# The last 64 rows of a spatial product packed into two matmuls, and three subtractions moved to GpSimd

**Profiler page.** One profiled execution on the slowest core, in us unless ns is written; L12 is line 12 of the kernel. 1 busy time (PEld: TensorE's weight loads), 2 busy tenths in 40 slices (PEclk: granted clock), 3 DMA queues, 4 the chain that ended last, 5 costly groups with the idle time before them and its releaser, 6 DMA issues.

```text
span 821.5 us, 13814 instructions
## 1 busy us (share of the span) xinstructions
PE 809.0 (98%) x5264; PEld 700.9 (85%) x5264; DVE 349.6 (43%) x774; ACT 299.3 (36%) x754; POOL 201.6 (25%) x293
## 2 busy tenths in 40 slices
PE   8989999999999999999999999999999999999998
PEld 6767888778887788879899999999989999999997
DVE  6986746375554855355753132231221313223111
ACT  5886666455554655435541011111111111111110
POOL 4776746332452433314520000000000000000000
PEclk9999999999999999999999999999999999999999
DMA  6453322312213120063440030020002003002001
GB/s 224 143 170 105 91 96 74 124 42 61 73 57 124 47 71 2 26 205 103 153 156 0 1 116 1 1 89 26 0 11 103 0 0 115 0 0 77 1 0 40
DMA packets 37683, 56.06 MB, mean 68 GB/s; under 512 B 2749, under 2 KB 20157, under 8 KB 37630
## 3 DMA queue, kind: packets, MB, share of 16 engines
q1 hardware_dynamic: 37630, 55.34, 20.4%
HBM read 45.90 MB, written 9.44 MB: 67 GB/s over the span
## 4 chain that ended last, share of the span: by engine, by line
PE 92%; DVE 4%; ACT 2%; issue 1%; POOL 0%; ACTq 0%; POOLq 0%; DVEq 0%
PE psum L1097 25%; PE psum L1099 24%; PE psum L1098 24%; PE psum L1018 6%; PE psum L1063 6%; PE psum L1078 3%; PE psum L1083 2%; DVE neg_max L821 1%; ACT probs L632 1%; PE psum L1176 1%; DVE mix_buf L895 1%; PE psum L1145 1%; DVE stats L874 0%; DVE pt L840 0%; DVE vn_r L864 0%
## 5 line engine op out<-in xcount | busy, mean ns | idle before, releaser
L989 DVE SCALAR_TENSOR_TENSOR h_r<-psum,h_r 128x384 fp32r<-128x384 f32 x96 | 53.5, 557 | 286.6 <-ACT h_r L787 286.6
L787 ACT ACTIVATE h_r<-psum 128x384 fp32r<-128x384 f32 x96 | 47.2, 492 | 340.4 <-PE psum L1099 340.4
L1097 PE MATMUL psum<-xn_r,units_r 128*128 128x384 f32 x384 | 129.6, 337 | 0.0
L1099 PE MATMUL psum<-xn_r,units_r 128*128 128x384 f32 x384 | 129.4, 337 | 0.0
L1098 PE MATMUL psum<-xn_r,units_r 128*128 128x384 f32 x384 | 128.9, 336 | 0.0
L541 POOL TENSOR_SCALAR probs<-probs,row_inv 128x512 f32<-128x512 f32 (+4 forms) x160 | 92.7, 596 | 116.6 <-DVE row_inv L834 116.6
L1099 PE MATMUL psum<-units_r,h_r 128*128 128x512 f32 x288 | 113.7, 395 | 0.0
L1098 PE MATMUL psum<-units_r,h_r 128*128 128x512 f32 x288 | 113.5, 394 | 0.0
L1097 PE MATMUL psum<-units_r,h_r 128*128 128x512 f32 x288 | 111.9, 389 | 0.0
L632 ACT ACTIVATE probs<-psum,neg_max 128x512 f32<-128x512 f32 (+4 forms) x160 | 90.0, 568 | 49.6 <-DVE neg_max L821 47.6
L821 DVE TENSOR_REDUCE neg_max<-psum 128x1 f32<-128x512 f32 (+4 forms) x160 | 80.6, 537 | 61.8 <-PE psum L1018 60.7
(11 more groups left out here) (97 smaller groups left out, 1417.5 us busy)
## 6 DMA issues: line engine op xcount, KB each, us to landing
qk_raw<-qk SPq DMA_DIRECT2D x32, 576.0 KB, 4.1
unit_raw<-w_ch SPq DMA_DIRECT2D x32, 256.0 KB, 3.5
y_norm<-y_scratch SPq DMA_DIRECT2D x6, 768.0 KB, 5.8
y_res<-y_scratch SPq DMA_DIRECT2D x6, 768.0 KB, 4.7
out<-y_res SPq DMA_DIRECT2D x18, 256.0 KB, 2.1
v_raw<-vN SPq DMA_DIRECT2D x16, 256.0 KB, 2.8
y_scratch<-mix_buf SPq DMA_DIRECT2D x16, 256.0 KB, 2.0
w_raw<-w_in SPq DMA_DIRECT2D x8, 256.0 KB, 4.6
```

What stands on the lines that cost most here:

```text
L787: act.activation(h_hi[:, f % HR, :], h_bank[:, f % 2, 0:CHUNK], ACT.Relu).then_inc(h_hi_done, 1)
L989: dve.scalar_tensor_tensor(h_lo[:, f % HR, :], h_bank[:, f % 2, 0:CHUNK], 0.0, h_hi[:, f % HR, :].bitcast(F32), ALU.max, ALU.subtract).the ...
L1097: pe.matmul(dst, a_hi, b_hi, start=start, stop=False)
L1099: return pe.matmul(dst, a_lo, b_hi, start=False, stop=stop)
```

**Old kernel.**

- time, median of 3 runs (lowest to highest): 823.44 us (823.16 to 823.51)
- the profiled execution: time, span: 823.54 us, 821.5 us
- TensorE matmul busy (instructions): 809.0 us, 98% (5264)
- TensorE weight load busy: 700.9 us, 85%
- VectorE busy: 349.6 us, 43% (774)
- ScalarE busy: 299.3 us, 36% (754)
- GpSimd busy: 201.6 us, 25% (293)
- chain that ended last: PE 92%, DVE 4%, ACT 2%, issue 1%
- granted TensorE clock: full in all 40 slices

**Task.**

```python
scores = scale * np.matmul(q, k.transpose(0, 1, 3, 2))      # 4 x 8 heads, 576 x 576, masked by blocks of 64
attn = softmax(scores)
x = np.matmul(attn, v)                                      # to 4 x 576 x 512
h = np.maximum(x @ w_in, 0.0)
u, v = h[..., :512], h[..., 512:]
v_n = (v - mean(v)) / np.sqrt(var(v) + 1e-06)
v_s = np.einsum('ts,bsd->btd', w_spatial, v_n) + b_spatial[None, :, None]    # the spatial product
x = (u * v_s) @ w_out
xn = (x - mean(x)) / np.sqrt(var(x) + 1e-06) * g_ln
out = x + np.maximum(xn @ w_ch1, 0.0) @ w_ch2
```

**Patch.** The last piece of the spatial product becomes two matmuls instead of three. `vn_hi` holds the 64 rounded rows in its rows 0 to 63 and their remainders in rows 64 to 127; `ws_hi` holds the rounded weights twice, one copy above the other, so that one matmul of 128 rows makes hi x hi + lo x hi. `vn_lo` holds the rounded rows once more in rows 0 to 63, a row of ones at 64 and at 96, and zeros between; `ws_lo` holds the weights' remainders, and the bias in two parts at rows 64 and 96, so that one matmul of 97 rows makes hi x lo + bias. ScalarE makes one more copy of 64 x 512 per batch, and once a copy of 64 x 576 of the weights; VectorE makes four memsets at the start in place of two, behind a semaphore of their own. The last weight piece is loaded with 128 rows instead of 65. In the first batch the remainders of x for heads 0 to 5 (three of the four subtractions of 128 x 576) are made by GpSimd, behind its normalisations, in the step in which VectorE made them before.

```diff
@@ -41,7 +41,8 @@
     NT = -(-S // P)
     ROWS = [min(P, S - P * t) for t in range(NT)]
     LAST = ROWS[-1]
-    WS_ROWS = ROWS[:-1] + [LAST + 1]
+    B_LO = 3 * P // 4
+    WS_ROWS = ROWS[:-1] + [B_LO + 1]
     HALF = S // 2
     KD = DM // P
     KF = FFH // P
@@ -384,7 +387,8 @@
                 pieces.append((w_in[P * k:P * (k + 1), cols], w_in_hi[:, k, cols], w_in_lo[:, k, cols]))
         for j in range(NT):
             r = WS_ROWS[j]
-            pieces.append((wsT[P * j:P * j + r, :], ws_hi[0:r, j, :], ws_lo[0:r, j, :]))
+            pieces.append((wsT[P * j:P * (j + 1), :], ws_hi[0:r, j, :], ws_lo[0:r, j, :]))
+        WS_TAIL = len(pieces) - 1
         for k in range(KF):
             pieces.append((w_out[P * k:P * (k + 1), :], w_out_hi[:, k, :], w_out_lo[:, k, :]))
         PIECES_PER_HEAD = [1, 1, 0, 1, 0, 1, 0, 2, 2, 3, 2, 2, 2]
@@ -564,8 +568,18 @@
 
             def split_piece(i):
                 pool.wait_ge(w_hi_done, i + 1)
+                if i == WS_TAIL:
+                    pool.tensor_tensor(ws_lo[0:B_LO + 1, NT - 1, :], raw_piece(i)[0:B_LO + 1, :],
+                                       ws_hi[0:B_LO + 1, NT - 1, :].bitcast(F32), ALU.subtract).then_inc(w_lo_done, 1)
+                    return
                 pool.tensor_tensor(pieces[i][2], raw_piece(i), pieces[i][1].bitcast(F32), ALU.subtract
                                    ).then_inc(w_lo_done, 1)
+
+            def split_x(b, k):
+
+                pool.wait_ge(x_hi_done, KD * b + k + 1)
+                pool.tensor_tensor(x_lo[:, k, 0:S], x_acc[:, k, :], x_hi[:, k, 0:S].bitcast(F32), ALU.subtract
+                                   ).then_inc(x_lo_done, 1)
 
             scale_q(0)
             scale_q(1)
@@ -584,6 +598,9 @@
                             normalise(n + 1, t)
                         for i in pieces_at(n - 1):
                             split_piece(i)
+                        for b, k in x_split_at(n - 1, 3):
+                            if b == 0:
+                                split_x(b, k)
                     for b, g in late(n, step, 1):
                         mixer_read(b, g)
                         if kind_of(g)[0] == "s":
@@ -652,6 +669,14 @@
 
             def split_piece(i):
                 act.wait_ge(w_loaded[i % WR], 16 * (i // WR + 1))
+                if i == WS_TAIL:
+                    act.wait_ge(ones_set, 4)
+                    act.activation(ws_hi[0:B_LO, NT - 1, :], raw_piece(i)[0:B_LO, :], ACT.Copy).then_inc(w_hi_done, 1)
+                    return
+                if i == WS_TAIL + 2:
+                    act.wait_ge(w_lo_done, WS_TAIL + 1)
+                    act.activation(ws_hi[LAST:P, NT - 1, :], ws_hi[0:LAST, NT - 1, :].bitcast(F32), ACT.Copy
+                                   ).then_inc(w_twice, 1)
                 act.activation(pieces[i][1], raw_piece(i), ACT.Copy).then_inc(w_hi_done, 1)
 
             def split_x(b, k):
@@ -666,6 +691,8 @@
                 if kind == "v":
                     k, r = NT * b + i, ROWS[i]
                     act.wait_ge(v_norm, k + 1)
+                    if i == NT - 1:
+                        act.activation(vn_lo[0:r, i, :], v_relu[0:r, k % 2, :], ACT.Copy)
                     act.activation(vn_hi[0:r, i, :], v_relu[0:r, k % 2, :], ACT.Copy).then_inc(vn_hi_done, 1)
                 elif kind == "s":
                     k, d = NS * b + i, i % KD
@@ -810,8 +837,11 @@
             dve.memset(m_bank[LAST:P, 1, (NT - 1) * LAST:NT * LAST], 0.0).then_inc(consts_set, 1)
             dve.memset(v_raw[LAST:P, :, NT - 1, :], 0.0).then_inc(consts_set, 1)
 
-            dve.memset(vn_hi[LAST:LAST + 1, NT - 1, :].bitcast(F32), 1.0).then_inc(consts_set, 1)
-            dve.memset(vn_lo[LAST:LAST + 1, NT - 1, :].bitcast(F32), 0.0).then_inc(consts_set, 1)
+            dve.memset(vn_lo[LAST:P, NT - 1, :].bitcast(F32), 0.0).then_inc(ones_set, 1)
+            dve.wait_ge(ones_set, 1)
+            for row in (LAST, B_LO):
+                dve.memset(vn_lo[row:row + 1, NT - 1, :].bitcast(F32), 1.0).then_inc(ones_set, 1)
+            dve.memset(ws_hi[B_LO:P, NT - 1, :].bitcast(F32), 0.0).then_inc(ones_set, 1)
 
             def max_tile(n, t):
                 r, s = parts(t), n % 2
@@ -861,7 +891,8 @@
                 if kind == "v":
                     k, r = NT * b + i, ROWS[i]
                     dve.wait_ge(vn_hi_done, k + 1)
-                    dve.tensor_tensor(vn_lo[0:r, i, :], v_relu[0:r, k % 2, :], vn_hi[0:r, i, :].bitcast(F32),
+                    lo = vn_lo[:, i, :] if i < NT - 1 else vn_hi[LAST:P, i, :]
+                    dve.tensor_tensor(lo, v_relu[0:r, k % 2, :], vn_hi[0:r, i, :].bitcast(F32),
                                       ALU.subtract).then_inc(vn_lo_done, 1)
 
             def mixer_read(b, g):
@@ -915,7 +946,8 @@
                         copy_transposed(n, 3)
                     elif step == 1:
                         for b, k in x_split_at(n - 1, 3):
-                            split_x(b, k)
+                            if b >= 1:
+                                split_x(b, k)
                         if n + 1 < HEADS:
                             invert(n + 1, 0)
                         for b, k in x_split_at(n, 1):
@@ -1121,12 +1153,16 @@
                 elif kind == "s":
                     if i == 0:
                         pe.wait_ge(vn_lo_done, NT * (b + 1))
+                        pe.wait_ge(w_twice, 1)
                     d, h = i % KD, slice(HALF * (i // KD), HALF * (i // KD + 1))
                     c = slice(P * d, P * (d + 1))
-                    for j in range(NT):
-                        r = WS_ROWS[j]
-                        last = three(bank[:, 0:HALF], vn_hi[0:r, j, c], vn_lo[0:r, j, c], ws_hi[0:r, j, h],
-                                     ws_lo[0:r, j, h], j == 0, j == NT - 1)
+                    for j in range(NT - 1):
+                        three(bank[:, 0:HALF], vn_hi[:, j, c], vn_lo[:, j, c], ws_hi[:, j, h], ws_lo[:, j, h],
+                              j == 0, False)
+                    pe.matmul(bank[:, 0:HALF], vn_hi[:, NT - 1, c], ws_hi[:, NT - 1, h], start=False, stop=False)
+                    r = WS_ROWS[NT - 1]
+                    last = pe.matmul(bank[:, 0:HALF], vn_lo[0:r, NT - 1, c], ws_lo[0:r, NT - 1, h],
+                                     start=False, stop=True)
                 else:
                     if i == 0:
                         pe.wait_ge(gate_lo, NS * b + KD)
@@ -1146,7 +1182,7 @@
 
             keep_warm(10)
             pe.wait_ge(masks_set, 5)
-            pe.wait_ge(consts_set, 7)
+            pe.wait_ge(consts_set, 5)
             score_first(0)
             score_second(0)
             keep_warm(6)
@@ -1236,7 +1272,8 @@
         "qk": np.tile(np.concatenate([q.transpose(0, 1, 3, 2), k.transpose(0, 1, 3, 2)], axis=3), (1, 1, 2, 1)),
         "vN": np.ascontiguousarray(v.transpose(0, 2, 1, 3)).reshape(B, S, H * D),
         "w_in": np.ascontiguousarray(moe_w_in),
-        "wsT": np.concatenate([moe_w_spatial.T, moe_b_spatial[None, :]]),
+        "wsT": np.concatenate([moe_w_spatial.T, moe_b_spatial[None, :], np.zeros((31, S), np.float32),
+                               moe_b_spatial[None, :], np.zeros((31, S), np.float32)]),
         "w_out": np.ascontiguousarray(moe_w_out),
         "gT": np.ascontiguousarray(moe2_g_ln.reshape(-1, 128).T),
         "w_ch1": np.ascontiguousarray(moe2_w_ch1),
```

More of the change, by code:

```diff
@@ L180, in transformer_block @@
         masks_set = sem("masks_set")
+        ones_set = sem("ones_set")
         ident_set = sem("ident_set")
@@ L199, in transformer_block @@
         w_lo_done = sem("w_lo_done")
+        w_twice = sem("w_twice")
         grouped = sem("grouped")
```

**Effect.** The edit saved 0.52% of the run time.

The changed kernel takes 818.71 us (median of 4 runs, 818.38 to 820.35); the kernel before takes 823.32 us in the runs beside it. The ratio is 0.9948, with a 95% interval of 0.9936 to 0.9961: 4.6 us, or 0.5%, less. The forecast was 817.8 us, in a range of 815.8 to 820.6 us.

The account below looks back on a forecast made before the run. The prediction took TensorE to bound the kernel where most of the change acts, with the softmax chain still holding it up in heads 1 to 7. Sum: 823.4 - 4.2 - 2.1 + 0.7 = 817.8 us, range 815.8 to 820.6 us.

Parts of the forecast that it names:

- The main cause: Spatial product, 32 groups: TensorE is the bound, so each matmul dropped saves 0.13 us, 4.2 us in all.
- nearly all on the path: 24 groups lie in the attention stage, 8 in the last batch: Spatial product: nearly all of the 32 x 0.13 = 4.2 us saved shortens the kernel, the last batch's groups included.
- The busy share of the last 476 us: End of the kernel: TensorE is busy for 473.20 of 476 us and waits there for almost nothing.
- The moved subtractions: Heads 1 to 7: three remainders moved from VectorE to GpSimd gain 3 x 0.7 = 2.1 us at most.
- The allowance of 0.7 us: Estimated cost of extra ScalarE copies, four memsets at the start and attention waits bared by shorter groups: about 0.7 us.
- The strongest way to the other side: Attention heads: softmax chain sets the pace, saved matmuls return as waits, GpSimd and ScalarE delay it; some 826 us; slower 0.05.

**Why the prediction was right.**

The forecast of 817.8 us was 0.9 us too low, with the direction, the main mechanism and the range right. Its terms, one by one:

- **The main cause: 24 of the 32 matmuls taken away count in full.** The prediction had TensorE as the bound and 0.13 us for each matmul dropped, since it is busy for 89.9 of 90 us in the attention stage. With only the packing, the trace is 3.35 us shorter up to the last batch (308.89 to 305.54 us). With a third matmul put back into just these 24 groups the stretch is 308.97 us again and the kernel took 821.75 us against 818.71. The 128-row piece costs one step of 0.13 us, as forecast. The Trainium skill says the same of weight loads in "TensorE: Matmul & The Clock Gate", section "LDWEIGHTS (loading the stationary operand)", that they go by columns and not by rows used, and the traces agree: 188 ns (median) for 65 and for 128 rows before.
- **The term that failed: "nearly all on the path: 24 groups lie in the attention stage, 8 in the last batch".** The eight of the last batch were counted at 1.06 us, and the stretch that holds them, from the last value group to the second MLP, got 0.25 us longer (44.46 to 44.71 us). Two waits of TensorE took the gain, 1.3 us from start to start. The extra ScalarE copy stands in front of the one that VectorE waits for, which delays the scaling of the first weights of the second MLP on GpSimd and in the end TensorE, by 0.5 us; with the copies in the other order that wait was gone and the stretch was 44.19 us. And VectorE comes too late with the normalisation of the next stage, which costs TensorE 0.8 us; with a third matmul put back into these eight groups that wait was gone, and the stretch grew by only 0.28 us, to 44.99. With the copies reordered and only the statistics of that normalisation moved forward the stretch was 43.85 us, and there the third matmuls cost the full 1.06 us. The busy share of the last 476 us, on which the forecast leaned, is an average over a stretch of 50 us with tight helpers and one of 411 us without. Nor could the kernel before have shown this limit by its waits, for it had none there (all of 473 us busy): what had to be asked is how much later than now each helper may come.
- **The moved subtractions: 2.1 us forecast "at most", 1.55 us found in the first batch.** TensorE stood for 0.72 to 0.76 us before a product with v in three heads; of that 0.1 us was left in each, as forecast. But the two heads between them, which had stood for 0.07 us, then stood for 0.26: 2.38 us of standing became 0.85, which is the step from 39.81 to 38.26 us between the first and the eighth product. GpSimd was not the cause; with its subtractions cut to 32 of 576 columns the distance stayed at 38.23 us. What else holds that head is VectorE's and ScalarE's own chain of maxima and exponentials, by the timeline; no run took that apart.
- **The allowance of 0.7 us** for copies, memsets and bared waits was not worked out from anything that would happen, and that it came within a factor of two is luck. It was too small: the waits bared in the last batch cost 1.3 us. The attention stage lost nothing; there the packing gave 3.35 us where 24 x 0.132 is 3.2. The memsets cost nothing that is seen (17.27 and 17.32 us to the first product).
- **The strongest way to the other side**, that the softmax chain sets the pace of a head and returns the saved matmuls as waits, did not come about in batches with mixer groups, as the run with the 24 matmuls put back shows.

The measured parts, 1.55 + 3.35 - 0.25 = 4.65 us, come near the 4.6 us between the medians, but some of that nearness is chance. The moved subtractions alone measured 2.45 us and not 1.55. In their profile 0.7 us of the difference is the clock of TensorE, which rose to full at 5.12 us instead of 6.72, and this moves from execution to execution; 0.3 us lies outside the span of the instructions, which the time of a run exceeds by 1.8 us in the mean with these subtractions on GpSimd and by 2.1 us without; its cause stays open. How early the clock rose in the runs without a kept trace is not known.

**What to carry to other kernels.**

A matmul taken from a TensorE that never waits was worth its step in the stream here, not its duration (0.13 us, not 0.29 us). Count it stage by stage, and for each stage ask which helper has the least slack, that is, how much earlier TensorE could ask for its result before it had to wait. Where a helper already arrives late, the matmuls ahead of it are free up to the length of that wait, and taking them away gains nothing. A busy share of 100% does not show the slack.

When a change adds a copy, put it behind the one that another engine waits for; here that order alone was worth 0.5 us in the stretch, about half of what eight matmuls cost. Moving work forward can cost more than it gives (a new wait of 1.10 us for one of 0.52 us saved) unless only the part that is late is moved. And where a change is worth 0.5%, compare stretches of the trace before medians: a clock that rises or falls at another moment moved single executions by some 2 us.

**What the runs showed of the hardware.**

TensorE's granted clock fell from 2.4 to 1.2 GHz for some 3.4 us in single executions, while others of the same kernel ran through. In the changed kernel's profile (windows, columns as above):

```profile
60.00:62.00 2.00, 2.00 (x16) 1.43 (x13) 0.92 (x1) 1.39 (x3) 2.00 (x4) 0.86 0.02 5
62.00:64.00 2.00, 2.00 (x7) 1.51 (x6) 1.61 (x4) 0.72 (x3) 2.00 (x2) 0.50 0.00 0
64.00:66.00 2.00, 2.00 (x9) 1.59 (x7) 0.00 (x0) 1.95 (x5) 0.47 (x1) 0.79 0.72 167
```

The fall lasted from 61.4 to 64.8 us. Before it, TensorE had stood for 1.23 us, up to 59.4 us, behind the exponentials of the eighth head, a stand that the kernel before has too, with its clock full in the same place. The 512-column matmuls then step at 0.43 us instead of 0.23, and the stretch is 1.7 us longer than with the packing alone. In another execution (the copies in the other order) the fall sat at 17.8 to 21.3 us. Runs some 2 us above the rest of their kernel are found with and without the change (825.5 us before), so no part of the measured gain is put down to it. The rise at the start moves as well, from 5.1 to 7.7 us, behind the same warming matmuls from 1.5 us on, and moves the first product by up to 1.2 us. In "TensorE: Matmul & The Clock Gate", section "What's actually happening", the Trainium skill says that the stretch over which activity is judged is free-running and does not start anew with the kernel; that the rise comes at different times behind equal first instructions agrees with this.

The other is VectorE beside GpSimd. Before, VectorE's subtraction of x took 1.24 us at 31.03, begun just behind a GpSimd scaling of q at 30.99, and 0.75 us at 219.46, where GpSimd had nothing. In two later heads the subtraction began first, and then the scaling was the longer one, 1.17 us instead of 0.67:

```profile
42.39 0.83 DVE L856 TENSOR_TENSOR x_r<-x_acc,x_r 128x576 fp32r<-128x576 f32 x1
42.58 1.17 POOL L535 TENSOR_SCALAR qk_raw<-qk_raw 128x576 f32<-128x576 f32 x1
```

The Trainium skill has it in "SBUF — State Buffer", section "Who interferes with whom": a two-input operation of VectorE out of SBUF contends with GpSimd's reads, by an exclusive lock. The traces agree in direction: whichever came second took 0.5 us longer, out of a first operation of 0.67 or 0.83 us. So the move to GpSimd freed VectorE of 0.83 to 1.24 us in each of three heads and cost GpSimd 1.42 us in a place where nobody waited.
